# Routing: a narrower search range in later rounds, tables built at the start, unread products, and the scale made ahead

### Which function is being tuned?

```python
# 1. gated linear attention, q/k/v/f_logit (4, 8, 768, 48)
f = 1.0 / (1.0 + np.exp(-f_logit))
for t in range(S):
    state = f[:, :, t, :, None] * state + np.einsum('bhd,bhe->bhde', k[:, :, t], v[:, :, t])
    y[:, :, t] = np.einsum('bhd,bhde->bhe', q[:, :, t], state)
# 2. routed experts: x (3072, 384), 8 experts of hidden size 1024, capacity 3072 / 8 = 384
logits = x @ w_gate
order = np.argsort(-logits.flatten())
for idx in order:                                  # greedy, best logit first
    tok, e = (int(idx) // E, int(idx) % E)
    if assigned[tok] >= 0 or counts[e] >= cap:
        continue
    assigned[tok] = e
    counts[e] += 1
for e in range(E):
    mask = assigned == e
    out[mask] = np.maximum(x[mask] @ w1[e], 0.0) @ w2[e]
# 3. a second network for all rows: w_in (384, 2048), w_out (2048, 384)
h = out @ w_in
return (h * np.clip(h + 3.0, 0.0, 6.0) / 6.0) @ w_out
```

### What does the change do?

Later rounds search only a sixteenth of the range, from the threshold that the round before found (all of it for an expert that had none yet), and need 3, 3, 4 and 4 steps in place of 3, 4, 5 and 5. The tables of the coarse grid are built right after the first constants; those of the exact rounds inside the branch that runs such rounds, with the vector that only the exact attention branch reads. The largest logit of 23 tiles is taken during the last attention unit and the scale's first product stands before the transposes. TensorE gets more products that nobody reads: 16 before the routing, 16 in the last step of each round, and the 20 after a threshold in four groups of five, each group waiting for a step of VectorE. VectorE widens nine tiles in three operations, ScalarE fifteen in three (before: six in two, and eighteen in three), and the count of VectorE goes to PSUM, that of ScalarE to SBUF.

```diff
-PART = NT // 4
+WIDE_DVE = (0, 3, 6, 9)
+WIDE_ACT = (9, 14, 19, 24)
...
-DIGITS = (3, 4, 5, 5)
+DIGITS = (3, 3, 4, 4)
+WINDOW = 1.0 / 16.0
...
-        logit = sb("logit", [P, NT, NE])
+        logit_peak = sb("logit_peak", [P, NT * NE + 1])
+        logit = logit_peak[:, 0:NT * NE].rearrange("p (n e) -> p n e", e=NE)
+        peak_so_far = logit_peak[:, NT * NE:NT * NE + 1]
...
+        count_d, unread = psum[:, ND + 16:ND + 17], p7[:, 0:P]
...
-                for part in range(1, 4):
-                    wide, narrow = widening(slice(PART * part, PART * part + PART))
+                for begin, end in zip(WIDE_ACT, WIDE_ACT[1:]):
+                    wide, narrow = widening(slice(begin, end))
                     act.copy(wide, narrow).then_inc(v_wide, 1)
...
             for r in range(COARSE):
                 widen_rest(r)
                 act.wait_ge(v_turned, r + 1)
                 if r == 0:
                     act.wait_ge(scaled, 2)
+                else:
+                    act.wait_ge(window_set, 4 * r - 1)
...
+            def grid_tables():
+                flat_above, flat_group = (ap[:, :, :].rearrange("p a b -> p (a b)") for ap in (above, group))
+                dve.wait_ge(rc, 4 + MOST)
+                dve.tensor_scalar(digit[:, :], nint[:, :], 15, None, ALU.bitwise_and).then_inc(tables_done, 1)
+                dve.wait_ge(tables_done, 1)
+                dve.tensor_copy(digit_f[:, :], digit[:, :])
+                dve.tensor_scalar(above_zero[:, :], digit[:, :], 0.0, None, ALU.is_gt)
+                dve.tensor_scalar(zero_lane[:, :], digit[:, :], 0.0, None, ALU.is_equal).then_inc(tables_done, 1)
+                dve.wait_ge(tables_done, 2)
+                dve.tensor_scalar(unit_lane[:, :], unit_step[:, :], digit_f[:, 0:1], None, ALU.mult).then_inc(tables_done, 1)
+                dve.tensor_scalar(flat_above, flat_group, above_zero[:, 0:1], None, ALU.mult)
+                dve.tensor_scalar(count_from[:, :], zero_lane[:, :], 2.0 * NTOK, (NTOK - ND) / 2 - CAP, ALU.mult, ALU.add)
+                dve.wait_ge(tables_done, 3)
+                dve.tensor_tensor(unit_move[:, 0:MOST - 1], unit_lane[:, 1:MOST], unit_lane[:, 0:MOST - 1], ALU.subtract)
+                dve.tensor_scalar(unit_key[:, :], unit_lane[:, 0:1], -2.0, None, ALU.add)
+                dve.tensor_scalar(unit_move[:, MOST - 1:2 * MOST - 1], unit_lane[:, :], -1.0, None, ALU.mult).then_inc(tables_done, 1)
+            grid_tables()
...
-            def set_up_digits():
-                dve.wait_ge(rc, 24)
-                dve.memset(base[:, :], -1)
-                dve.memset(offs[:, :, STEPS:STEPS + 1], 0)
-                step(dve.tensor_scalar(digit[:, :], nint[:, :], 15, None, ALU.bitwise_and))
-                dve.tensor_scalar(digit_less[:, :], digit[:, :], -1.0, 0.0, ALU.add, ALU.max)
-                dve.tensor_scalar(zero_lane[:, :], digit[:, :], 0.0, None, ALU.is_equal)
-                dve.tensor_tensor(under[:, :], table(base[:, :]), shift[:, :], ALU.logical_shift_left)
...
-            def set_up_weights():
-                dve.scalar_tensor_tensor(out=offs[:, 1, 0:STEPS], in0=under[:, :], scalar=base[:, 0:1], in1=offs[:, 1, 0:STEPS],
-                                         op0=ALU.bitwise_xor, op1=ALU.bitwise_or)
-                flat_above = above[:, :, :].rearrange("p a b -> p (a b)")
-                flat_group = group[:, :, :].rearrange("p a b -> p (a b)")
-                dve.tensor_scalar(above_zero[:, :], zero_lane[:, :], -1.0, 1.0, ALU.mult, ALU.add)
-                step(dve.tensor_copy(digit_f[:, :], digit[:, :]))
-                step(dve.tensor_scalar(flat_above, flat_group, above_zero[:, 0:1], None, ALU.mult))
-                dve.tensor_scalar(flat_group, flat_group, weight[:, 0:1], None, ALU.mult)
...
+            def peak_of_others(known):
+                dve.wait_ge(l_copied, NT - 1)
+                dve.tensor_reduce(peak_so_far, flat(logit[:, 0:NT - 1, :]), AX.X, ALU.max,
+                                  apply_absolute_value=True).then_inc(known, 1)
...
-                    if b == 0:
-                        set_up_digits()
-                    if b == 1:
-                        set_up_weights()
                     if b == 2:
                         test_steep()
-                        set_up_keys()
                     if b == 3:
                         read_steep()
+                        peak_of_others(measured)
...
-                for tiles in (slice(0, PART // 2), slice(PART // 2, PART)):
-                    wide, narrow = widening(tiles)
+                for begin, end in zip(WIDE_DVE, WIDE_DVE[1:]):
+                    wide, narrow = widening(slice(begin, end))
                     dve.tensor_copy(wide, narrow).then_inc(v_wide_first, 1)
...
             def measure():
 
-                dve.tensor_reduce(peak[:, :], flat(logit[:, :, :]), AX.X, ALU.max, apply_absolute_value=True).then_inc(measured, 1)
+                dve.wait_ge(measured, 1)
+                dve.tensor_reduce(peak[:, :], logit_peak[:, (NT - 1) * NE:NT * NE + 1], AX.X, ALU.max,
+                                  apply_absolute_value=True).then_inc(measured, 1)
+
+            def set_scale():
+
                 dve.wait_ge(peak_turned, 1)
                 dve.tensor_reduce(peak_all[:, :], peak_ps, AX.X, ALU.max).then_inc(measured, 1)
-                dve.wait_ge(measured, 2)
+                dve.wait_ge(measured, 3)
...
+            def set_window(r):
+
+                found = base[:, :].bitcast(F32)
+                dve.tensor_scalar(wide_lane[:, :], found, bottom[:, 0:1], 1.0 - WINDOW, ALU.is_le, ALU.mult).then_inc(window_set, 1)
+                dve.wait_ge(window_set, 4 * r - 3)
+                dve.scalar_tensor_tensor(out=window[:, :], in0=wide_lane[:, :], scalar=WINDOW, in1=scale[:, :],
+                                         op0=ALU.add, op1=ALU.mult).then_inc(window_set, 1)
+                dve.wait_ge(window_set, 4 * r - 2)
+                dve.scalar_tensor_tensor(out=coarse_first[:, :], in0=unit_lane[:, 0:1], scalar=window[:, 0:1], in1=found,
+                                         op0=ALU.mult, op1=ALU.add).then_inc(window_set, 1)
+                dve.tensor_scalar(step_size[:, :], unit_step[:, :], window[:, 0:1], None, ALU.mult).then_inc(window_set, 1)
+                dve.wait_ge(window_set, 4 * r)
...
+            measure()
             choose(0)
             for r in range(COARSE):
                 make_values(r)
                 if r == 0:
-                    measure()
+                    set_scale()
+                else:
+                    set_window(r)
                 coarse(r)
...
             def turn_values(r):
                 for n in range(NT):
-                    if n in (0, PART // 2):
-                        pe.wait_ge(v_wide_first, 2 * r + n // (PART // 2) + 1)
-                    elif n % PART == 0:
-                        pe.wait_ge(v_wide, 3 * r + n // PART)
+                    if n in WIDE_DVE[:-1]:
+                        pe.wait_ge(v_wide_first, 3 * r + WIDE_DVE.index(n) + 1)
+                    elif n in WIDE_ACT[:-1]:
+                        pe.wait_ge(v_wide, 3 * r + WIDE_ACT.index(n) + 1)
                     last = pe.transpose(value_at(n), vsel[:, n, :, :].rearrange("p e j -> p (e j)"), ident[:, :])
-                    if isinstance(r, int) and r == 0:
-                        if n == PART - 1:
-                            pe.wait_ge(measured, 1)
-                            pe.matmul(peak_ps, peak[:, 0:1], ident[:, :], start=True, stop=True).then_inc(peak_turned, 1)
-                        if n == 3 * PART - 1:
-                            pe.wait_ge(measured, 3)
-                            pe.matmul(scale_ps, ones[0:1, :], octave[:, :].bitcast(F32), start=True, stop=True).then_inc(scale_spread, 1)
+                    if isinstance(r, int) and r == 0 and n == WIDE_ACT[2] - 1:
+                        pe.wait_ge(measured, 4)
+                        pe.matmul(scale_ps, ones[0:1, :], octave[:, :].bitcast(F32), start=True, stop=True).then_inc(scale_spread, 1)
                 last.then_inc(v_turned, 1)
...
+            warm(16)
             pe.wait_ge(x_copied, NT)
+            pe.wait_ge(measured, 2)
+            pe.matmul(peak_ps, peak[:, 0:1], ident[:, :], start=True, stop=True).then_inc(peak_turned, 1)
             for r in range(COARSE):
                 turn_values(r)
                 for i in range(DIGITS[r]):
+                    if i and i == DIGITS[r] - 1:
+                        pe.wait_ge(bits_ready, BEFORE[r] - r + i)
+                        for _ in range(16):
+                            pe.matmul(unread, ones_b[:, :], ones_b[:, :], start=True, stop=True)
                     pe.wait_ge(ok_ready, BEFORE[r] + i + 1)
                     pe.matmul(digit_ps, above[:, :, :].rearrange("p a b -> p (a b)"), ok[:, :], start=True, stop=True).then_inc(n_ready, 1)
                 warm(2)
                 threshold(r)
                 if r < COARSE - 1:
```

(129 more changed lines are left out.)

3 lines of the change are left out of this document (removed).

### Where does the old version spend its time?

How to read it: one execution, slowest core, us unless ns; L and a number is a source line. 1 busy time by engine, 2 the same in 40 slices (tenths; PEclk the granted TensorE clock), 3 DMA queues, 4 the chain that set the end, 5 groups by cost and what they waited for, 6 DMA issues and landing times.

```text
span 899.3 us, 15468 instructions
## 1 busy us (share of the span) xinstructions
PE 826.0 (92%) x5919; PEld 796.6 (89%) x5919; DVE 391.0 (43%) x734; ACT 353.5 (39%) x640; POOL 325.7 (36%) x250
## 2 busy tenths in 40 slices
PE   6999999855329999999999999999999999999995
PEld 5998998744318999999999999999999999999995
DVE  6887777655661333243234224314423332431331
ACT  4666666344551333243233323323323331432332
POOL 5766766531402441161244226025324411701001
PEclk8999999766658999999999999999999999999999
DMA  9888787022101040122112102112210401200000
GB/s 196 178 182 198 168 192 181 33 81 71 70 1 54 1 141 13 41 71 71 52 48 92 42 11 76 64 52 70 70 52 0 140 15 37 70 0 27 1 1 27
DMA packets 126805, 65.02 MB, mean 72 GB/s; under 512 B 102448, under 2 KB 119856, under 8 KB 126768
## 3 DMA queue, kind: packets, MB, share of 16 engines
q1 hardware_dynamic: 123696, 55.09, 22.9%
q0 software_dynamic: 3072, 9.44, 3.2%
HBM read 55.07 MB, written 9.44 MB: 72 GB/s over the span
## 4 chain that ended last, share of the span: by engine, by line
PE 69%; DVE 6%; ACT 1%; issue 1%; DMA 0%; POOL 0%; DVEq 0%; POOLq 0%; ACTq 0%
PE psum L1501 22%; PE psum L1503 22%; PE psum L1502 22%; DVE junk L1143 3%; PE psum L1440 1%; PE psum L1512 1%; DVE yl L1250 1%; ACT yh L840 0%; PE psum L1466 0%; DMA xs<-x_rows,ids 0%; DVE coarse_key L1168 0%; ACT junk_a L813 0%; DVE ok L1150 0%; PE psum L1459 0%; ACT in_column L817 0%
## 5 line engine op out<-in xcount | busy, mean ns | idle before, releaser
L1256 DVE SCALAR_TENSOR_TENSOR psum<-rg,psum 128x384 f32<-128x384 f32 x128 | 71.9, 562 | 155.3 <-ACT rg L844 155.3
L844 ACT ACTIVATE rg<-psum,three 128x384 f32<-128x384 f32 x128 | 74.4, 581 | 153.2 <-PE psum L1503 153.2
L1501 PE MATMUL psum<-yh,w_high 128*128 128x384 f32 x384 | 130.7, 340 | 0.8
L1501 PE MATMUL psum<-w_high,gh 128*128 128x384 f32 x384 | 128.4, 334 | 0.3 <-DVE gl L1259 0.3
L1503 PE MATMUL psum<-yh,w_low 128*128 128x384 f32 x384 | 128.5, 335 | 0.0
L1502 PE MATMUL psum<-yl,w_high 128*128 128x384 f32 x384 | 128.5, 335 | 0.0
L1503 PE MATMUL psum<-w_high,gl 128*128 128x384 f32 x384 | 128.3, 334 | 0.0
L1502 PE MATMUL psum<-w_low,gh 128*128 128x384 f32 x384 | 128.3, 334 | 0.0
L682 POOL DMA_INDIRECT out_dram<-ys,ids x24 | 24.0, 1001 | 255.7 <-ACT ys L859 251.1
L1246 DVE SCALAR_TENSOR_TENSOR hl<-psum,hh 128x384 fp32r<-128x384 f32 x64 | 35.7, 558 | 165.5 <-ACT hh L834 165.5
L1259 DVE SCALAR_TENSOR_TENSOR gl<-psum,gh 128x384 fp32r<-128x384 f32 x128 | 71.4, 558 | 72.3 <-ACT gh L848 72.3
(11 more groups left out here) (204 smaller groups left out, 1629.3 us busy)
## 6 DMA issues: line engine op xcount, KB each, us to landing
raw<-in_moe_w_dram SPq DMA_DIRECT2D x16, 1536.0 KB, 6.5
f_in<-in_f_logit_dram SPq DMA_DIRECT2D x24, 192.0 KB, 3.8
k_in<-in_k_dram SPq DMA_DIRECT2D x24, 192.0 KB, 4.0
q_in<-in_q_dram SPq DMA_DIRECT2D x24, 192.0 KB, 4.2
v_in<-in_v_dram SPq DMA_DIRECT2D x24, 192.0 KB, 3.7
x_rows<-x_nat SPq DMA_DIRECT2D x24, 192.0 KB, 3.3
raw<-in_moe_w_in_dram SPq DMA_DIRECT2D x12, 256.0 KB, 4.5
raw<-in_moe_w_out_dram SPq DMA_DIRECT2D x12, 256.0 KB, 3.1
```

Of the source, the lines that this page charges most:

```text
L844: act.activation(rg[:, j % 2, :], banks[j % 3][:, 0:CAP], ACT.Relu, bias=three[:, 0:1]).then_inc(r_done, 1)
L1256: dve.scalar_tensor_tensor(out=bank, in0=rg[:, j % 2, :], scalar=6.0, in1=bank, op0=ALU.min, op1=ALU.mult).then_inc(gg_done, 1)
L1501: pe.matmul(bank, high, rhs_high, start=start, stop=False)
```

### What were the times without the change?

| | us |
|---|---|
| median of 3 runs | 894.11 (893.37 to 898.99) |
| the profiled execution | 901.11, span 899.3 |
| TensorE's last logits products end | 183.05 |
| first choice of the routing (L1077) begins | 183.97 |
| first transposes begin, first count begins | 185.66, 190.88 |
| first count minus first transpose, round 1 | 5.1 (with two products for the scale between) |
| the 24 transposes of rounds 2, 3, 4 | 4.76, 4.22, 4.34 |
| last threshold (L1459) begins | 257.50 |
| first expert product | 278.75 |

### What was expected?

The prediction took the last attention units, the first turning of values and a strictly serial search to set the time where the change acts: 7.8 + 6.5 + 1.3 + 1.5 = 17.1 us, from 894.1 to 877, between 872.5 and 883.

### Did it help?

The edit saved 1.0% of the run time.

The changed kernel takes 887.40 us (median of 4 runs, 887.17 to 887.79), the kernel before 894.09 (4 runs, 893.37 to 898.99): 6.7 us faster by the medians. The ratio of the runs is 0.9897 with a 95% interval of 0.9862 to 0.9933, so about 1% faster, well short of the 17 us forecast. The traced execution of the changed kernel took 887.46 us, at its median. That of before took 901.11 us, 7 us above its own median, and the earlier trace rows come from it.

A forecast was written before the change was run, and what follows sets the result against it.

The forecast's parts named there:

- The forecast for the search: In the serial threshold search: steps of 2.59 us, none overlapped, fall from seventeen to fourteen, so 7.8 us go.
- The window was forecast to be free: In the search: the window is computed while TensorE turns the values, so it should cost nothing.
- the 6.5 us for the tables: Last attention units: without the tables TensorE neither stands 2 us nor runs at half clock; up to 8 us, counted as 6.5.
- The forecast of 1.3 us for the first turning of the values: First turning: without two detours for the scale and on a warmer TensorE, 3.8 us expected against 5.10, so 1.3 us.
- The forecast of 1.5 us for the later turnings: Turnings after the first, 4.76, 4.22 and 4.34 us: unread products should bring each near 3.8, together 1.5 us.
- What follows the search moves up unchanged: After the search: everything moves up unchanged, its first weights ready well before; no gain or loss counted.
- The feared exact round: Routing: a bad threshold leaves an expert over capacity; one exact round of eight steps, some 31 us, gives about 908 us.

### Why the forecast of 17 us was wrong where the kernel gained 6.7

**The main cause of the gain is the shorter search.** With the old 3, 4, 5 and 5 search steps over the whole range and everything else as changed, the kernel took 895.75 us against 894.37 for the kernel before on the same chip, a ratio of the runs of 1.0004 (0.9986 to 1.0021); with fourteen steps it takes 887.40. The steps of a round form one chain without overlap, so each dropped step counts in full: the four rounds took 45.25 us with seventeen steps and 37.43 with fourteen, 7.82 us for three.

**The forecast for the search was 7.8 us, three steps of 2.59, and the search brought 6.7 in all: right mechanism, with a small cost left out.** The three steps did bring 7.8, but the steps that stay became 1.1 us dearer together: the second trace of before has 44.13 us for the four rounds. A step takes 2.62 us for 2.59; in it the reading of VectorE's accumulator takes 0.14 us for 0.08. The window was forecast to be free, but the first step of a later round takes 2.70 us for 2.58, as VectorE now makes the moves of the new window between its count and its verdict, which before it did only in the first round. The first step of all took 3.09 us for 2.70; VectorE took up the next key 0.69 us after TensorE's sum in place of 0.3. What holds it was not found; with the exact rounds' tables back in the attention units it was 0.29 us again.

**The step that failed most is the 6.5 us for the tables.** The argument was: the tables make the mask late, TensorE stands for 2 us, the clock falls to half, and the products until 183 us run at half clock. All of that was in the trace, and against that trace the logits do end 6.50 us sooner (176.55 for 183.05). But the trace was of an execution of 901.11 us, 7 us above the median of 894.09. A second trace of before, of 895.36 us, shows the same 2.00 us of standing and the same fall, with the clock back at full from 173 us on and the logits' end at 178.31. The long stretch at half clock is what a few executions pay, not the median one: of 28 executions of the kernel before on one chip, only the four longest (900.7 to 901.6 us) had a mean granted clock of 0.943 to 0.945 like the first trace, and of 17 on another chip none was below 0.950. The Trainium skill, "TensorE: Matmul & The Clock Gate", section "What's actually happening", says that one kernel shows 6, 11 or 14 slow products at its start from run to run. The two traces of before show such a spread in the middle of a kernel, about 4 and 19 us. Against the second trace, the changed kernel's logits end only 1.76 us sooner, and 3.10 us with the loads as quick as before (see slower loads below); that is about what the tables were worth in place of 6.5. Building the tables of the exact rounds in the attention units again made the logits end 0.57 us later; TensorE stood there for 0.54 us without a fall of the clock. The tables moved to the start cost nothing there: TensorE begins with f at 4.46 us in both kernels.

The times may also have become steadier. On one chip 28 executions of the kernel before lay between 892.6 and 901.6 us, 17 of three changed kernels (tiles begun at a multiple of 64 bytes; no unread products ahead of the routing; exact tables in the attention units) between 885.9 and 889.7. But ten executions with the old number of steps, where the mask is not late either, spread from 893.1 to 897.3 us, so that the late mask is behind the spread is not shown.

**A loss of 1.3 to 2 us was not foreseen at all: slower loads.** The change puts one element behind the logits and a few small tiles ahead of q, k, f and v. The start addresses of these four moved from 64 to 160 past a multiple of 256 bytes. The median load of f takes 4.6 us for 3.8 and 3.5 in the two traces of before, the queue's packets 28.5% of the span for 22.9%, and the third load of f is used at 14.01 us for 12.01 and 11.88. Starting the area 416 bytes further, which gives the old remainders, brought these back to 3.6 us, 23.2% and 12.27 us, and the logits' end to 175.21. Rounding up to 64 bytes (remainder 192) did not: 13.93 us. So the start address is the cause. The Trainium skill, "DMA: Bandwidth & Descriptors", section "How a descriptor splits into AXI transactions", says of reads that a transaction must start from a 256-byte-aligned address, so that one that begins off it fetches from the boundary below. By that a piece that crosses a boundary takes one transaction more. Here the address that moved is the one written to, in SBUF. The pieces of q, k and f have 48 x 4 = 192 bytes and lie 256 bytes apart: from 64 they end on the boundary, from 160 or 192 they cross it. The direction of the traces agrees, but that this is the mechanism was not tried by itself: v (4.7 us for 3.7), in pieces that lie 192 bytes apart and cross the boundary in part at either start, and the stores of x on the same queue (4.1 for 3.3) slowed about as much.

**The forecast of 1.3 us for the first turning of the values came to 0.4.** Without the detours for the scale the transposes do run faster: first transpose to first count is 4.21 us, for 5.22 and 6.23 in the two traces of before (the 5.1 that the forecast used ends with the last transpose). But they begin 4.20 us after the logits end, not 2.60, behind the sixteen unread products. These stand in the program behind the branch of the exact attention and start only at 178.67, 2.12 us after the logits' end. Without those products the transposes began after 3.07 us and were slower: 8.13 us from logits to first count against 8.41, and 887.01 us in all. The delay and the clock nearly cancel.

**The forecast of 1.5 us for the later turnings did not come, and it too was read from the first trace.** It was "each near 3.8 us" for 4.76, 4.22 and 4.34, which by its own numbers is 1.9 and not 1.5. The three turnings of the changed kernel took 4.35, 3.47 and 3.41, together 11.2 us, so near 3.8 each. But the second trace of before has 11.4 (3.68, 3.67 and 4.07) without the new unread products. From a threshold to the next first count the three gaps sum to 20.68 us, against 20.59 in that trace (22.47 in the first). Nor do the products make the clock steady there: five changed kernels of fourteen steps took from 3.5 to 4.7 us for the same 24 transposes of the third round.

**"What follows the search moves up unchanged" missed 0.8 us, and the clock goes with it.** In the traces the expert part takes 621.27 us for 620.46. Its first three microseconds ran at a granted clock of 0.50, against 0.70 in the second trace of before. The same holds over the other changed kernels: in three traces with 1.00 there the expert part took 619.26 to 619.70 us, in the two others with 0.50 it took 621.2 and 621.8. Why the clock was low there in some was not looked into.

In the traces the sum is 893.6 - 885.6 = 8.0: 1.76 before the logits' end, 0.42 in the first turning, 6.61 in the search (6.70 in the rounds, 0.09 lost between them), nothing in the placing, and 0.81 lost in the experts. Against the forecast of 17.1 the 9.1 us that are missing are 3.4 for the tables, 1.3 for the loads, 0.9 for the first turning, 1.6 for the later ones, 1.1 for dearer steps and 0.8 in the experts. The feared exact round did not run: the trace has 14 counts and no more.

### What carries over to other kernels?

Before a term is read from a trace, compare the traced execution's own time with the median: seven microseconds more mean that some stretch of it is not the typical one, and a stretch at half clock is the first suspect. The mean granted clock of each timed run, beside its time, tells how common such a stretch is. A step taken out of a serial chain pays in full; count what the change adds to the steps that stay. When a change adds or grows a tile, look at where the tiles behind it now start: here loads in pieces of 192 bytes slowed by a fifth to a quarter from a shift of 96 bytes.

### What did the runs show of the hardware?

- Two executions of one program, with the same 2.00 us of standing and the same fall of the clock, were at half clock for some 4 us and some 19 us.
- TensorE standing for 0.54 us between the same products left the clock at full.
- With the tiles of the 192-byte pieces at a start of 64 past a multiple of 256 bytes in SBUF, the queue's packet times between 22 and 150 us add up to 79.8% of 16 engines' time; at 160 to 108.8%, for nearly the same bytes (23.07 and 23.72 MB), and at 192 to 106.6%.
- The same expert part took 619.3 to 619.7 us in three traces whose clock was at full in its first 3 us, and 621.2 to 621.8 in three where it was at half.
